# One order of bank turns, an addition on another engine, and pieces one slot earlier, in a fused attention and mixture kernel

### What does this kernel compute?

```python
# attention: B, H, S, D = 2, 8, 576, 64; top_k = 32
scores = scale * np.matmul(q, k.transpose(0, 1, 3, 2))
kth = np.partition(scores, -top_k, axis=-1)[..., -top_k:-top_k + 1]
scores = np.where(scores >= kth, scores, -1000000000.0)
attn = np.exp(scores - np.max(scores, axis=-1, keepdims=True))
attn = attn / (np.sum(attn, axis=-1, keepdims=True) + 1e-09)
x = np.matmul(attn, v)            # then (1152, 512)
# experts: N, D, E, F = 1152, 512, 8, 1024; capacity 288
logits = x @ w_gate
expert_idx = np.argmax(logits, axis=1)
...       # up to 288 tokens per expert, in order
h = np.maximum(np.einsum('ecd,edf->ecf', disp, w1), 0.0)
y = np.einsum('ecf,efd->ecd', h, w2)
# MLP: d_ff = 2048
h = x @ w_in
P = a[0] + a[1] * h + a[2] * h2 + a[3] * h3
Q = 1.0 + np.abs(b[0]) * np.abs(h) + np.abs(b[1]) * h2
return (P / (Q + 1e-06)) @ w_out
```

### Which lines change?

Four things change. A piece after the first twelve waits until the use just before it has been emptied, and no longer until the use two before it has. The transpose of a finished tile moves from head 6 to head 5, and its logits from head 7 to head 6. The addition of the epsilon to the sums of exponentials moves from GpSimd to VectorE, both it and the reciprocal to head 3, and the normalisation from head 5 to head 4. In the part before slot 0, ScalarE copies the first scores out before the keys of head 1, and TensorE makes the second scores after the keys of head 2 and two query pieces.

```diff
@@ -321,12 +321,12 @@
         def x_piece(i):
 
             n, h = divmod(i, H)
+            return n - 1 if h == 5 and 0 < n < NT else None
+
+        def logit_piece(i):
+
+            n, h = divmod(i, H)
             return n - 1 if h == 6 and 0 < n < NT else None
-
-        def logit_piece(i):
-
-            n, h = divmod(i, H)
-            return n - 1 if h == 7 and 0 < n < NT else None
 
 
         USE = {}
@@ -362,12 +362,6 @@
         def prep_bank(use):
 
             return bank((6, 7, 4, 5)[use % 4] if use < FIRST else 6 + use % 2)
-
-        def last_use_of_bank(use):
-
-            if use >= FIRST + 2:
-                return use - 2
-            return use - 4 if use >= 4 else None
 
 
 
@@ -566,13 +560,6 @@
                 low = pr[x % NPR][:, 1].bitcast(I32)
                 nc.gpsimd.tensor_tensor(low, low, pr[x % NPR][:, 0].bitcast(I32), ALU.subtract).then_inc(s_le, 1)
 
-            def sums(n):
-
-                pool.wait_ge(s_xe, 2 * n + 2)
-                if n:
-                    pool.wait_ge(s_xn, n)
-                nc.gpsimd.tensor_scalar(rv[:], xu[:, :, D], EPS, None, ALU.add).then_inc(s_ri, 1)
-
             def normalise(n):
 
                 pool.wait_ge(s_ri, 2 * n + 2)
@@ -596,9 +583,7 @@
                     sum_pairs(i + 2)
                 if h == 3 and n < LAST:
                     q_low(n + 1)
-                if h == 3 and 0 < n < NT:
-                    sums(n - 1)
-                if h == 5 and 0 < n < NT:
+                if h == 4 and 0 < n < NT:
                     normalise(n - 1)
                 if n == LAST - 2:
                     first_low(0, h)
@@ -759,6 +744,10 @@
 
             def sums(n):
 
+                dve.wait_ge(s_xe, 2 * n + 2)
+                if n:
+                    dve.wait_ge(s_xn, n)
+                nc.vector.tensor_scalar(rv[:], xu[:, :, D], EPS, None, ALU.add).then_inc(s_ri, 1)
                 dve.wait_ge(s_ri, 2 * n + 1)
                 nc.vector.reciprocal(rv[:], rv[:]).then_inc(s_ri, 1)
 
@@ -768,7 +757,7 @@
                 n, h = divmod(i, H)
                 of_greater(i, M1)
                 of_greater(i - 1, M3)
-                if h == 4 and n:
+                if h == 3 and n:
                     sums(n - 1)
                 of_greater(i, R1)
                 of_greater(i - 1, R3)
@@ -1046,10 +1035,10 @@
             k_out(0, 0)
             k_out(0, 1)
             q_out(0, 1, 0)
+            k_high(2)
+            scores_out(0)
             k_out(1, 0)
             k_out(1, 1)
-            k_high(2)
-            scores_out(0)
             k_high(3)
             scores_out(1)
             k_out(2, 0)
@@ -1194,11 +1183,13 @@
         def _(pe):
             def prep_in(use):
 
-                before = last_use_of_bank(use)
-                if before == BY_DVE:
-                    pe.wait_ge(s_pd, 1)
-                elif before is not None:
-                    pe.wait_ge(s_pe, emptied(before))
+                if use < FIRST:
+                    if use - 4 == BY_DVE:
+                        pe.wait_ge(s_pd, 1)
+                    elif use >= 4:
+                        pe.wait_ge(s_pe, emptied(use - 4))
+                else:
+                    pe.wait_ge(s_pe, emptied(use - 1))
 
             def k_turn(g, half):
                 use = USE["k", g, half]
@@ -1358,11 +1349,11 @@
             k_turn(1, 0)
             k_turn(1, 1)
             scores(0)
-            scores(1)
             k_turn(2, 0)
             k_turn(2, 1)
             q_turn(0, 0, 1)
             q_turn(0, 1, 1)
+            scores(1)
             k_turn(3, 0)
             k_turn(3, 1)
             pe.wait_ge(s_vo, 1)
```

More of the change, by code:

```diff
@@ L323, in x_piece @@
             n, h = divmod(i, H)
-            return n - 1 if h == 6 and 0 < n < NT else None
+            return n - 1 if h == 5 and 0 < n < NT else None
         def logit_piece(i):
             n, h = divmod(i, H)
-            return n - 1 if h == 7 and 0 < n < NT else None
+            return n - 1 if h == 6 and 0 < n < NT else None
         USE = {}
```

### What does the profiler show before the change?

One profiled execution on the slowest core, in us unless ns is written; L12 is line 12 of the kernel. 1 busy time (PEld: TensorE's weight loads), 2 busy tenths in 40 slices (PEclk: granted clock), 3 DMA queues, 4 the chain that ended last, 5 costly groups with the idle time before them and its releaser, 6 DMA issues.

```text
span 822.1 us, 15909 instructions
## 1 busy us (share of the span) xinstructions
PE 758.3 (92%) x5562; PEld 710.3 (86%) x5562; DVE 641.7 (78%) x1614; ACT 512.2 (62%) x930; POOL 357.9 (44%) x523
## 2 busy tenths in 40 slices
PE   5899999999999998839999999999859999999997
PEld 4788888998888888739999999999758998999896
DVE  3999999999999999725555545555469988888885
ACT  6676766666677775525545555554557767677773
POOL 4656555454668774140000000000039768766674
PEclk9899999999999999959999999999969999999999
DMA  9730000500000220033474666555711002000101
GB/s 195 174 134 14 2 14 1 218 14 2 15 2 14 104 69 36 2 144 132 133 249 146 201 192 218 175 172 194 262 39 38 1 1 78 1 0 1 39 1 38
DMA packets 47499, 71.22 MB, mean 87 GB/s; under 512 B 21313, under 2 KB 22849, under 8 KB 47426
## 3 DMA queue, kind: packets, MB, share of 16 engines
q1 hardware_dynamic: 45986, 65.56, 25.6%
q0 software_dynamic: 1440, 4.72, 1.7%
HBM read 56.12 MB, written 14.16 MB: 85 GB/s over the span
## 4 chain that ended last, share of the span: by engine, by line
PE 64%; DVE 23%; issue 5%; POOL 3%; ACT 2%; DMA 2%; DVEq 0%; ACTq 0%; POOLq 0%
PE bank L1404 17%; PE bank L1405 16%; PE bank L1406 16%; DVE best L719 8%; DVE pairs L721 5%; PE bank L1291 4%; DVE best L740 3%; DVE pairs L738 2%; DVE pairs L702 2%; PE bank L1267 2%; PE bank L1257 2%; PE bank L1398 1%; PE bank L1390 1%; DVE joined L749 1%; PE bank L1243 1%
## 5 line engine op out<-in xcount | busy, mean ns | idle before, releaser
L923 DVE RECIPROCAL r<-c 128x384 f32<-128x384 f32 x48 | 122.5, 2552 | 25.5 <-POOL c L658 25.3
L863 DVE TENSOR_TENSOR wl<-raw,wh 128x1024 fp32r<-128x1024 f32 x72 | 87.5, 1224 | 67.5 <-ACT wh L1088 67.5
L994 ACT ACTIVATE probsT<-bank 96x768 f32<-96x768 f32 x72 | 58.1, 807 | 97.1 <-PE bank L1274 97.1
L719 DVE MAX8 best<-pairs 128x8 f32<-128x288 f32 x288 | 117.0, 452 | 0.0
L647 POOL DMA_INDIRECT x_rows<-slots_out,slot_index x9 | 11.3, 1254 | 238.7 <-DMA slots_out<-y_rows 237.2
L1291 PE MATMUL bank<-v_rows,probsT 96*128 96x65 f32 (+1 forms) x960 | 106.3, 264 | 3.9 <-ACT probsT L994 3.6
L1291 PEld LDWEIGHTS bank<-v_rows,probsT 96*128 96x128 f32 (+1 forms) x960 | 102.0, 181 | 8.5 <-ACT probsT L994 7.0
L721 DVE MATCH_REPLACE8 pairs<-best,pairs 128x288 f32<-128x288 f32 x216 | 95.8, 452 | 0.0
L560 POOL TENSOR_TENSOR pairs<-scores 128x288 int32<-128x288 int32 x72 | 57.5, 799 | 68.9 <-ACT scores L980 68.1
L1404 PE MATMUL bank<-xTh,wh 128*128 128x288 f32 x256 | 79.4, 310 | 0.0
L1088 ACT ACTIVATE wh<-raw 128x1024 fp32r<-128x1024 f32 x72 | 75.3, 1055 | 2.6
(11 more groups left out here) (143 smaller groups left out, 2156.7 us busy)
## 6 DMA issues: line engine op xcount, KB each, us to landing
raw<-in_moe_w SPq DMA_DIRECT2D x16, 2048.0 KB, 9.1
slots_in<-zeros SPq DMA_DIRECT2D x18, 256.0 KB
slot_rows<-slots_in SPq DMA_DIRECT2D x8, 576.0 KB, 10.1
slots_out<-y_rows SPq DMA_DIRECT2D x24, 192.0 KB, 8.8
raw<-in_moe_w_in SPq DMA_DIRECT2D x2, 2048.0 KB, 8.9
v_rows<-in_v SPq DMA_DIRECT2D x16, 144.0 KB, 4.4
out_rows<-out_rows SPq DMA_DIRECT2D x9, 256.0 KB, 2.3
q_rows<-in_q SPq DMA_DIRECT2D x8, 256.0 KB, 3.0
```

The lines of the kernel that those rows point to most:

```text
L719: ins = nc.vector.max(best, cur)
L863: nc.vector.tensor_tensor(piece(wl[slot], c), piece(raw[which], c), piece(wh[slot], c).bitcast(F32), ALU.subtract).then_inc(s_wl, 1)
L923: nc.vector.reciprocal(rS[x][:], cS[x][:]).then_inc(s_d2, 1)
L994: nc.scalar.activation(pT[x % 2][:], T_ps[0:KP, 0:KJ * P], ACT.Exp, scale=SCALE).then_inc(s_ex, 1)
```

### What were the times without the change?

| what | value |
|---|---|
| median of three runs | 824.05 us |
| the profiled execution's own time | 823.83 us |
| span of the profile | 822.1 us |
| TensorE (PE) busy | 758.3 us, 92% |
| VectorE (DVE) busy | 641.7 us, 78% |
| ScalarE (ACT) busy | 512.2 us, 62% |
| GpSimd (POOL) busy | 357.9 us, 44% |

### What happened to the run time?

The edit cost 2.4% of the run time.

The changed kernel took 845.74 us (median of four runs, 841.33 to 846.67) against 823.94 us before: a ratio of 1.0243, with a 95% interval of 1.0205 to 1.0281. It is slower, and beyond the forecast range of 827 to 838 us. The profiled execution has a span of 845.5 us, 23.4 more than before.

What follows compares the result with a forecast made beforehand. VectorE was taken to set the top-k pace (busy 311.14 of 315 us), TensorE close behind. Terms for waits, addition and start, less relief, summed to +9.5 us, less 1 for lag: 832.5 us, 8 in 10 between 827 and 838.

Steps and rivals of the forecast that it cites:

- The main cause: Top-k stage: each turn into a prep bank waits until ScalarE has emptied the turn before it, the weightiest edit.
- the sign: Whole kernel: slower by over 0.5%, given a chance of 0.85.
- The price of one wait: Slots with two turns: the second begins about 1.05 us later, behind the 0.81 us exponential and 0.40 us kT copy.
- The step that failed: Tiles 1 and 2, six of eight slots with two turns: +3.5 us a tile, +7, less 1 for lag carried in.
- The first tile: Tile 0, four two-turn slots: 3.8 us less roughly 2 us by which TensorE may lag, so +2 us.
- The addition on VectorE: Six tiles where VectorE still paces: the moved addition costs 0.2 us each, read from its twin, +1.2 us.
- Relief from moving the last pieces: From tile 3 on: the slot with a q turn and logits is relieved, taking back 1 of 1.33 us VectorE idling.
- The start: Before slot 0: scores(1) comes behind four more turns, but ScalarE frees scores(0) earlier; +0.3 us.
- The outcome that was held against the forecast: Lag swallows most waits, lighter last slots remove 3.9 us VectorE idling: 822 us; chances within 0.5% 0.11, faster 0.04.

### Why was the prediction wrong?

- **The main cause was named and the sign was right; the time was not.** The forecast was 832.5 us, from 827 to 838; measured were 845.74 us. The cause is the wait of a preparing piece for the use just before it, which sits in the other bank. With that wait alone taken back, the changed kernel took 826.81 us in place of 845.74, so 18.9 of the 21.8 us lost hang on it.
- **The price of one wait was right.** The second piece of a slot was forecast to begin 1.05 us later, behind the 0.81 us exponentials and the 0.40 us copy of the key piece on ScalarE. TensorE idled 1.03 us there. Slots with two pieces were forecast at 5.28 us and the one with logits at 5.8; they took 5.35 and 5.93, against 4.2 before. Copying the key piece ahead of the exponentials cut the wait to 0.50 us and the time to 836.49 us: about half of the price is the place in ScalarE's queue, the rest is the handover.
- **The step that failed: tiles 1 and 2, the second and third group of 128 query rows, were summed as if TensorE kept its clock.** The forecast had 7 us there, less 1. At the full clock that is right: with the waits kept and filled by throwaway transposes, these tiles cost 6.5 us. In the changed kernel they cost 14.5. TensorE idled 1 us in most slots, was busy 1.61 of 2.40 us just before 92.4 us, and then had half the clock for 13.8 us and once more for 3.2 us, in the stage in which it set the pace. The slots at half the clock took 8.23 and 8.34 us. Filling the waits brought the kernel to 838.06 us, 7.7 less, with the full clock all through tiles 1 and 2: idling brought the clock down, and the clock cost 7.7 us, more than half of the 13.2 us by which the forecast missed. The Trainium skill, "TensorE: Matmul & The Clock Gate", section "What's actually happening", says that the gate goes by how busy TensorE has been recently; the trace agrees. The trace of the kernel before already shows such a fall: TensorE was busy 2.22 of 3.30 us from 110 us on, and then had half the clock for 3.4 us. The forecast has no term for it. What a fall hangs on beyond the idling is open: in the changed kernel the same idling went on for 33.8 us at the full clock between the two falls, and each kernel has one trace.
- **The first tile was forecast at +2; it was +2.9.** The forecast took four waits at 3.8 us, where four of 1.05 us are 4.2, less 2 us by which TensorE may lag. VectorE starved once, for 2.79 us, when TensorE's lag was used up. The mechanism was right, but the size has a part of the slow TensorE too: its matmuls took one and a half times as long up to 27 us (0.59 us, later 0.38). With the waits filled, and the full clock from 26 us on, this tile cost 1.5 us.
- **The addition on VectorE was forecast at 1.2 us; it was worth 3.5 us alone** (828.48 against 824.95). It was priced by a twin that reads PSUM while GpSimd has nothing to do: it takes 0.16 us, 0.2 us from its start to the next. In the loop it took up to 0.80 us, ending at the same time as GpSimd's subtraction (139.08 and 0.81 us, against 139.12 and 0.79 us). From the fourth tile on VectorE fell back by 2.2 us in the changed kernel, and by 3.2 us with the addition alone; in the tiles before, the addition cost nothing on balance, as VectorE's reciprocal no longer waited for GpSimd's addition (0.46 and 1.00 us in the kernel before). The Trainium skill, "SBUF — State Buffer", section "Who interferes with whom", says that VectorE and GpSimd share a pair of SBUF ports as an exclusive lock, that a `tensor_scalar` can enter the mode that takes it, and that the second to issue blocks until the first is done; the durations here agree, also where the addition began with the subtraction or just before it and took 0.15 us (69.76 against 69.77 us in the changed kernel).
- **The sum had nothing for what came behind the last tile.** GpSimd's first scatter of rows started 3.1 to 3.3 us after the slot numbers were ready in the five kernels that have the addition on VectorE, the changed one among them, and 1.02 us in the three that leave it on GpSimd. This cost the changed kernel 2.0 us. With the addition alone it was 2.3 us, in an execution of 829.64 us, the slowest of its five, so that this and the 3.2 us come to more than the 3.5 us of the medians. Why is open.
- **Relief from moving the last pieces was forecast at 1 us from the fourth tile on.** Moved alone they bring nothing (825.32 us, ratio 1.0020, interval 0.9996 to 1.0044), as the transpose then waits 1.65 us for the normalisation. In the changed kernel with the old wait, which has the earlier normalisation too, VectorE starved nowhere from 40 us to the last tile, where before it had starved 0.54, 0.94 and 0.39 us; so the relief is there in the whole change, and the addition costs more. The wait without the moved pieces took 858.19 us, since three pieces in a row then stand behind each other (1.03 and 1.37 us).
- **The start was forecast at +0.3; it was +1.55.** The second scores went behind four more pieces while TensorE was slow (0.44 us a matmul, where later it is 0.30). Three more kernels have the same order at the start, and they were 1.38 and 0.13 us later than the kernel before at the same place, and 0.93 us earlier; in the last of them most matmuls of the first and second scores took 0.29 to 0.30 us. So this term depends on the state of TensorE in the first 15 us, and up to 1.4 of the 18.9 us that went with the wait can be of this kind.
- **The outcome that was held against the forecast did not come.** It was that TensorE's lag of about 2 us swallows most waits. The lag was swallowed in the first tile already, and TensorE could not win it back in slots of 5.3 us against VectorE's 4.4.

### What carries over to other kernels?

A wait for the use just before in place of the last use of the same bank turns two banks into one; its price is the time until the other engine gets round to emptying it, so look at what stands ahead in that engine's queue, and count only slots with more than one such piece. Where an added wait makes TensorE the pace-setter and lets it idle in every slot, price the slots at the halved clock as well as at the full one, above all if the page before shows drops of PEclk: here the clock cost 7.7 us on top of about 11. Take the duration of a small operation moved to VectorE from a place where GpSimd is busy with SBUF data, not from a quiet stretch.

### What did the runs show of the hardware that was not expected?

- Idle gaps of about 1 us per slot of 5.3 us, with TensorE busy 3.77 of 4 us and then 1.61 of 2.4 us, came before the drop to half the clock; with the same gaps filled by transposes of the identity, no drop came in this stage.
- VectorE's addition of 128x8 values took 0.15 to 0.20 us where it began before GpSimd's 0.80 us subtraction, within 0.01 us of its start or in its last 0.2 us. It took 0.42 to 0.80 us where it began from 0.02 to 0.41 us into the subtraction, and then ended 0.03 us after it. The reciprocal of the same values took 0.20 us in either case.
- The first indirect DMA of GpSimd starts late in every kernel in which eight small additions were taken from GpSimd's loop. In the changed kernel the slot numbers were ready at 368.47 us plus 0.17, and before at 347.38 plus 0.17:

```profile
371.74 1.24 POOL L622 DMA_INDIRECT slots_in<-x_all,slot_index  x1 [12.95 <-ACT x_all L1056]
```

```profile
348.57 1.25 POOL L637 DMA_INDIRECT slots_in<-x_all,slot_index  x1 [10.87 <-ACT x_all L1067]
```

  GpSimd waited for nothing else that the trace shows. In each of the five kernels with the late start, one instruction packet of 8 KB moved on queue q14 2.0 to 2.1 us before the scatter (at 369.72 us in the changed kernel), and in the three others none did in the 20 us before it; that a load of instructions is what holds GpSimd up was not tried.
